# Row turns behind first-layer products, and down products in 4 and 6 parts

### Which function is being tuned?

```python
# 1. attention, (4, 8, 576, 64): only the 32 largest scores of a row count
scores = q @ k.T / 8
scores = where(scores >= kth_largest(scores, 32), scores, -1e9)
x = softmax(scores) @ v                      # -> (2304, 512)
# 2. MLP: 512 -> 2048 -> 512
h = x @ w_in
g = where(h > 0, h, exp(min(h, 0)) - 1)
x = g @ w_out
# 3. the best of 8 experts for each token, 512 -> 1024 -> 512
logits = normalised(x) @ normalised(expert_emb).T / tau
e = argmax(logits);  gate = softmax(logits)[e]
out = gate * (relu(x @ w1[e]) @ w2[e])
```

### What was edited?

The rows of block 0 are turned behind hidden products 1 and 3 of block 1 (before: ahead of 1 and 5). The rows of block 1 are turned behind hidden products 1, 3 and 5 of block 0 of the next batch (before: one after the other ahead of that batch). The narrow block's down products have 4 parts and the wide block's 6 (before: 6 and 4). A batch now has 72 positions. The MLP starts one slot later, so that one more slot's positions come after the attention slots. The counts of the banks' uses are adapted, since batch 0 turns no rows of a batch ahead of it.

```diff
-        START = NPAIR * TPU[0] + LAG
+        START = NPAIR * TPU[0] + LAG + 1
...
-            BESIDE = (1, 5)
-            PARTS = (6, 4)
+            BEHIND = ((1, 3), (1, 3, 5))
+            PARTS = (4, 6)
             positions = []
             for blk in range(2):
                 for i in range(FC):
-                    extra = [("rows", 0, BESIDE.index(i), 0, 1)] if blk and i in BESIDE else []
-                    positions.append(extra + [("hidden", blk, i, 0, 1)])
+                    extra = [("rows", 1 - blk, BEHIND[1 - blk].index(i), 0, 1)] if i in BEHIND[1 - blk] else []
+                    positions.append([("hidden", blk, i, 0, 1)] + extra)
                 for d in range(KD):
                     positions += [[("down", blk, d, part, PARTS[blk])] for part in range(PARTS[blk])]
-            positions += [[("rows", 1, i, 0, 1)] for i in range(len(ROWS[1]))]
...
-                        numbered[-1].append((kind, blk, i, by_act[1], 0, used[0], free))
+                        numbered[-1].append((kind, blk, i, 0 if blk else by_act[1], 0, used[0], free))
...
+        FIRST_ROWS = [at for at, ops in enumerate(MLP_POSITIONS) for op in ops if op[:2] == ("rows", 1)]
+
+        def left_out(mb, at):
+            return RPL if mb else sum(at > first for first in FIRST_ROWS)
+
+        def uses(mb, bank_, n, at):
+            return BANK_USES[bank_] * mb + n - (left_out(mb, at) if bank_ == 0 else 0)
+
+        def freed(mb, bank_, n, at):
+            return ACT_USES[bank_] * mb + n - (left_out(mb, at) if bank_ == 0 else 0)
...
                 for kind, blk, i, part, parts, n, (by_act, chunk) in mlp_at(m, pos):
                     bank_ = 0 if kind == "rows" else i % 2
+                    if (kind, blk, mb) == ("rows", 1, 0):
+                        continue
                     if part == 0 or kind == "rows":
-                        wait(pe, mlp_free[bank_], ACT_USES[bank_] * mb + by_act)
+                        wait(pe, mlp_free[bank_], freed(mb, bank_, by_act, 2 * m + pos))
                         wait(pe, g_done, FC * 2 * mb + chunk if chunk else 0)
...
-            for m in range(LEFT, ROWS_STEP):
+            for m in range(LEFT, MLP_STEPS):
                 mlp(B - 1, m, 0)
                 mlp(B - 1, m, 1)
```

More of the change, by code:

```diff
@@ L320, in mlp_schedule @@
                         by_act[bank_] += kind != "hidden"
-                        chunk[bank_] = FC * blk + i + 1 if kind == "hidden" else 0
+                        if kind != "rows":
+                            chunk[bank_] = FC * blk + i + 1 if kind == "hidden" else 0
             return numbered, used, by_act
@@ L333, in attention_moe_program @@
         EARLY = max(at for at, ops in enumerate(MLP_POSITIONS) for op in ops if op[0] == "hidden") // 2 + 1
-        EARLY_SUMS = [op[6][0] + 1 for ops in MLP_POSITIONS for op in ops if op[0] == "rows"][len(ROWS[0]) - 1]
-        ROWS_STEP = min(m for m in range(MLP_STEPS) if MLP_POSITIONS[2 * m][0][:2] == ("rows", 1))
-        LAST_DOWN = [ACT_USES[op[2] % 2] * (B - 1) + op[6][0] + 1 for ops in MLP_POSITIONS for op in ops
+        EARLY_SUMS = [op[6][0] + 1 for ops in MLP_POSITIONS for op in ops if op[:2] == ("rows", 0)][-1]
+        LAST_DOWN = [freed(B - 1, op[2] % 2, op[6][0] + 1, len(MLP_POSITIONS)) for ops in MLP_POSITIONS for op in ops
                      if op[:2] == ("down", 1) and op[3] == 0]
@@ L443, in _ @@
             for par in range(2):
-                sp.wait_ge(mlp_done[par], BANK_USES[par] * (B - 1) + LAST_HIDDEN[1][par])
+                sp.wait_ge(mlp_done[par], uses(B - 1, par, LAST_HIDDEN[1][par], len(MLP_POSITIONS)))
             for par in range(2):
@@ L988, in x_high @@
                     for par in range(2):
-                        wait(act, mlp_done[par], BANK_USES[par] * (b - 1) + LAST_HIDDEN[blk][par])
+                        wait(act, mlp_done[par], uses(b - 1, par, LAST_HIDDEN[blk][par], len(MLP_POSITIONS)))
                 act.copy(x_h[blk][:, j * n:(j + 1) * n], x_f[:, 0:n]).then_inc(xh_done, 1)
@@ L1000, in mlp @@
                     bank_ = 0 if kind == "rows" else i % 2
-                    N = BANK_USES[bank_] * mb + (n + 1)
+                    if (kind, blk, mb) == ("rows", 1, 0):
+                        continue
+                    N = uses(mb, bank_, n + 1, 2 * m + pos)
                     if kind == "hidden":
@@ L1016, in mlp @@
                     else:
-                        tile = row_tile(mb, blk, i)
+                        tile = row_tile(mb - blk, blk, i)
                         off, rows_ = ROWS[blk][i]
-                        tok = S * mb + blk * NB[0] + off
+                        tok = S * (mb - blk) + blk * NB[0] + off
                         wait(act, mlp_done[0], N)
@@ L1080, in norms @@
                 if k == 0:
-                    act.wait_ge(mlp_free[0], ACT_USES[0] * (B - 1) + EARLY_SUMS)
+                    act.wait_ge(mlp_free[0], freed(B - 1, 0, EARLY_SUMS, len(MLP_POSITIONS)))
                 else:
```

### What does the profiler show before the change?

One profiled execution on the slowest core, in us unless ns is written; L12 is line 12 of the kernel. 1 busy time (PEld: TensorE's weight loads), 2 busy tenths in 40 slices (PEclk: granted clock), 3 DMA queues, 4 the chain that ended last, 5 costly groups with the idle time before them and its releaser, 6 DMA issues. The chain is left out here.

```text
span 1263.7 us, 23900 instructions
## 1 busy us (share of the span) xinstructions
PE 1154.0 (91%) x7271; PEld 917.1 (73%) x7271; DVE 916.0 (72%) x3405; ACT 735.1 (58%) x1720; POOL 563.1 (45%) x768
## 2 busy tenths in 40 slices
PE   4566799999999998999999999998999999999997
PEld 2344587778677777867877786787787788888886
DVE  4989999979759997975999797599128566346351
ACT  4567686667457666754776675576354266336341
POOL 3787756645536664553666555355100011211111
PEclk9867899999989998998999899899999999999999
DMA  7310011200001120000111000000006155344411
GB/s 226 99 39 12 6 24 25 47 23 6 7 27 24 25 47 23 7 6 26 25 24 38 26 13 6 27 1 2 9 23 261 38 182 206 140 169 172 172 36 39
DMA packets 80356, 73.00 MB, mean 58 GB/s; under 512 B 60454, under 2 KB 60454, under 8 KB 79728
## 3 DMA queue, kind: packets, MB, share of 16 engines
q1 hardware_dynamic: 74096, 56.13, 14.2%
q0 software_dynamic: 3520, 10.75, 2.5%
q10 hardware_dynamic: 2624, 4.72, 1.1%
HBM read 62.14 MB, written 10.22 MB: 57 GB/s over the span
## 5 line engine op out<-in xcount | busy, mean ns | idle before, releaser
L531 POOL TENSOR_TENSOR probs<-scores,probs 128x576 f32<-128x576 f32 x144 | 203.8, 1415 | 248.4 <-ACT probs L957 248.1
L709 PE MATMUL mlp<-g,wout 128*128 128x320 f32 (+1 forms) x1024 | 276.8, 412 | 0.0
L1211 DVE MAX8 top<-larger_of 128x8 f32<-128x288 f32 x576 | 246.0, 448 | 1.4
L709 PEld LDWEIGHTS mlp<-g,wout 128*128 128x128 f32 x1024 | 186.4, 191 | 61.8 <-issue 18.6
L1220 DVE MATCH_REPLACE8 larger_of<-top,larger_of 128x288 f32<-128x288 f32 x432 | 189.1, 443 | 0.0
L700 PE MATMUL mlp<-x_h,win_h 128*128 128x256 f32 (+1 forms) x512 | 166.6, 325 | 11.3 <-DVE g L1327 10.9
L700 PE MATMUL mlp<-x_l,win_h 128*128 128x256 f32 (+1 forms) x512 | 155.2, 303 | 0.0
L700 PE MATMUL mlp<-x_h,win_l 128*128 128x256 f32 (+1 forms) x512 | 155.0, 303 | 0.0
L950 ACT COPY scores<-sc 128x288 f32<-128x288 f32 x288 | 103.7, 406 | 85.6 <-PE sc L647 68.5
L489 POOL TENSOR_TENSOR smaller_of<-scores 128x288 int32<-128x288 int32 x144 | 115.1, 799 | 79.0 <-ACT scores L950 50.7
L1327 DVE SCALAR_TENSOR_TENSOR g<-g,mlp 128x256 f32<-128x256 f32 (+1 forms) x128 | 57.4, 449 | 104.9 <-ACT g L1011 104.6
(11 more groups left out here) (232 smaller groups left out, 2127.7 us busy)
## 6 DMA issues: line engine op xcount, KB each, us to landing
w_exp<-in_moe_w SPq DMA_DIRECT2D x16, 2048.0 KB, 14.0
raw_q<-in_q SPq DMA_DIRECT2D x64, 64.0 KB, 2.1
raw_k<-in_k SPq DMA_DIRECT2D x32, 128.0 KB, 2.3
vals<-in_v SPq DMA_DIRECT2D x32, 128.0 KB, 2.4
g<-in_moe_w_in SPq DMA_DIRECT2D x4, 1024.0 KB, 5.5
wout<-in_moe_w_out SPq DMA_DIRECT2D x1, 4096.0 KB, 14.1
x_rows<-g ACTq DMA_DIRECT2D x12, 256.0 KB, 2.0
x_rows<-g ACTq DMA_DIRECT2D x8, 192.0 KB, 2.1
```

The costliest lines, as they stand in the source:

```text
L531: pool.tensor_tensor(pr, scores[:, T % NSC, :], pr, ALU.subtract).then_inc(mask_done, 1)
L709: mm = pe.matmul(mlp_ps[bank_][:, 0:NB[blk]], wout[:, c, i * P:(i + 1) * P], g[:, c * NB[blk]:(c + 1) * NB[blk]], start=(c == 0), stop=(c ...
L1211: ins = dve.max(ranks(T, half, 8 * r, 8 * r + 8), folds(T, half))
```

### How long did it take before?

| | |
|---|---|
| median of 3 runs | 1266.42 us (1264.69 to 1268.91) |
| profiled execution, its own time | 1265.41 us |
| span of its profile | 1263.7 us |
| PE busy | 1154.0 us (91%) |
| DVE busy | 916.0 us (72%) |
| ACT busy | 735.1 us (58%) |
| POOL busy | 563.1 us (45%) |
| L709, down products, PE busy | 276.8 us, 1024 records |
| L700, hidden products, PE busy | 476.8 us, 1536 records (three groups) |

### Faster or slower?

New time over old: 0.9627, so faster.

The changed kernel took 1218.45 us (median of 4 runs, 1216.66 to 1220.24), the kernel before 1265.56 us beside it. The ratio is 0.9627 (95% interval 0.961 to 0.9644), so 47.1 us less. The profiled execution has a span of 1217.1 us against 1263.7 us.

The account below looks back on a forecast made before the run. TensorE and VectorE were taken as nearly level where the change acts, TensorE setting the pace more often. Terms: 12 + 16 + 12 + 3 - 5 = 38 us less, giving 1228 us, range 1210 to 1247.

Parts of the forecast that it names:

- The waits and the clock at the row turns: Row turns and first-layer products for g: two thirds of 25 us waits go, 16 us; less low clock gives 12 us.
- That the turns find their bank free sooner behind a product of the other bank: Row turns between batches, before serial on one bank with 2.13 us idle: behind another bank's product they wait less.
- The parts: Down products: eight slots of two positions lose about 1.2 us overload each; 4 us for each of three batches, 12 us.
- The late activations of the wide block: Wide block's first product, one slot after its activations instead of four: may wait 1 to 2 us a batch, 5 us in all.
- The ends: At the kernel's end, better filled slots bring about 3 us beyond the 5 us that the later start costs.
- The way to slower, 1278 us: TensorE waits 5 us a batch for activations, loses 5 more at low clock, turns still stall; slower by over 0.3%: 0.04.

### Why was the prediction right?

The forecast was 1228 us, 38 us less than before, in a range of 1210 to 1247 us; measured were 1218.45 us, 47.1 us less. Direction and main mechanism were right. Of the terms, the row turns came out as forecast, the parts were put too low, and two that stood in the sum, the late activations and the gain at the end, never came. Row turns alone (29.3 us) and the parts on top (17.3 us) make up the 47 us.

The main cause is that the row turns no longer stall TensorE. With them alone, parts and start as before, the kernel took 1235.6 us, 29.3 us less. Before, TensorE waited 15.4 us at row turns between 180 and 860 us. The narrow block's two turns each stood directly behind a first-layer product of their own bank, whose g ScalarE and VectorE had still to compute, and the wide block's three shared one bank in series, where the second waited 2.1 us for ScalarE's copy and square of the first. After, these waits are 1.9 us. What they carry with them is about as large: where the row turns alone were moved, the profiled execution has TensorE busy 18.6 us less (1154.0 to 1135.4 us) with the same records. Between two batches the granted clock was 0.50 from 364 to 373 us, that is 1.2 in place of 2.4 GHz, after a stretch of 3 us in which TensorE was busy 1.01 us; VectorE, which is fed by the scores and the mask, had 1.50 us of work in 12. The Trainium skill ("TensorE: Matmul & The Clock Gate", What's actually happening) says that the clock follows how busy the array has been recently; the trace agrees, with 1.01 us of 3 busy ahead of the 0.50 and a clock of 1.00 in every window from 180 to 876 us of the changed kernel.

- **The waits and the clock at the row turns: 16 + 12 us forecast.** The sum is nearly what the row turns bring alone (29.3 us). Its two halves came out in about the forecast's sizes too, the clock's somewhat larger. With the whole change, waits at row turns and of hidden products fell by 14.3 us (24.6 to 10.3), and TensorE's busy time by 16.7 us with the same records. With the row turns alone, waits at row turns and for g fell by 14.6 us (24.6 to 10.0) and busy time by 18.6 us, in an execution that was 5 us faster than the median of that kernel.
- **That the turns find their bank free sooner behind a product of the other bank.** Shown: with the turns spread as changed, but ahead of the product, the kernel took 1244.1 us, 25.7 us more, and all fifteen turns waited. With the wide block's three turns left in series it took 1235.6 us, 17.1 us more. Spreading the turns without moving them behind a product was worth 8.9 us (1253.1 to 1244.1 us).
- **The parts: 12 us forecast, 4 a batch, from the overload of the wide block's slots.** Measured: 17.3 us (1235.7 us with the old parts in the changed kernel). The reason was half right. The two down phases became shorter by 2.7 us a batch, 8.1 us in three, which is less than the 12. Another 10.0 us in three batches came from the wide block's hidden products behind them, where the forecast had nothing. So that the term wasn't far off is partly luck. In the changed kernel with the narrow block in 6 parts again, TensorE is ahead of VectorE when it reaches the first row turn, waits 1.6 to 1.9 us for g and in two of three batches falls to about half clock; in 4 parts VectorE is level and the turn starts at once. With 6 parts and the old start that wait was 0.4 to 0.6 us only, so it hangs on the start as well. This is the term that was mis-sized: the slots were costed one by one and not by who leads at their end.
- **The late activations of the wide block: 5 us lost, forecast.** This step failed. The changed kernel's trace has no wait of TensorE for x_l, the low part of the activations, at all. One slot of lead is enough. The forecast compared one slot of lead with four, where the case to compare with was none: with the start put back by one slot the kernel took 1238.1 us, 19.6 us more, and waited 4.8 us in each of three batches. The forecast treated the later start as a cost of 5 us to be earned back at the end; it is what the new parts need, and with the old parts it cost nothing (1235.7 us with the later start, 1235.6 us with the old one). The row turns with the new parts and the old start are no better than the row turns alone (1238.1 against 1235.6 us).
- **The ends: 3 us gained beyond the later start, forecast.** Not there, within what one trace can tell. The start costs 3.3 us (first hidden product at 149.20 in place of 145.92 us); the last batch's narrow block takes 4.8 us less and its wide hidden products 1.6 us less, and from its first wide down product to the end it takes 3.1 us more (322.4 against 319.2 us). So the ends sum to nothing. In part the 3.1 us are a clock of 0.95 over the first 75 us of that stretch, where it was 1.00 before; its cause wasn't tried.
- **The way to slower, 1278 us,** needed TensorE to wait 5 us a batch for the activations. That wait is real (4.8 us), but one slot later it is gone.

What each part is worth depends on the others, and the sum of single effects isn't the whole: row turns alone 29 us, parts with the later start alone 12 us, together 47 us. The 6 us between are barely clear of the noise, since the 12 us can be 8 to 16 by their interval. A possible reason, which no run isolates: parts that let VectorE catch up matter more once a turn needs only VectorE's g to go on, and turns behind a product matter more once VectorE is level.

### What carries over to other kernels?

A small step that needs a bank or a result of the step just ahead of it belongs behind a piece of independent work at least as long as its wait: here 1.4 to 1.8 us of products filled a wait of 1.2 us on average, fifteen times, and that was worth 25.7 us. A stall of 2 us on the pacing engine is to be priced with what it drags along, the clock and the starved neighbour, which here about doubled it: 15.4 us of waits at the row turns, 29.3 us gained by moving them. When slots are rebalanced, ask at each border which engine leads, and whether an input that had several slots of lead still has one: with one there was no wait, with none 4.8 us a batch.

### What did the runs show of the hardware?

With the old parts in the changed kernel, one idle gap of 1.87 us, in a window of 4 us in which TensorE was busy 2.13 us and otherwise had small transposes and logits, was followed by a clock of 0.54 and 0.60 in the next two windows. The long serial stretch is not needed for that. Nor does the length of one gap decide it: with the turns ahead of the products all fifteen turns waited, but between 180 and 860 us the clock fell behind four of them only. A gap of 2.06 us that ended at 361.35 us was followed by windows of 1.00 up to 376 us, and one of 1.30 us that ended at 376.23 us by windows of 0.85 and 0.58.
